# State tokens' block moved ahead of the last token block, three blocks unrolled as one sequence, and the first stage reordered

**Profiler page.** One profiled execution on the slowest core, in us unless ns is written; L12 is line 12 of the kernel. 1 busy time (PEld: TensorE's weight loads), 2 busy tenths in 40 slices (PEclk: granted clock), 3 DMA queues, 4 the chain that ended last, 5 costly groups with the idle time before them and its releaser, 6 DMA issues.

```text
span 1457.3 us, 20358 instructions
## 1 busy us (share of the span) xinstructions
PE 1434.8 (98%) x7840; PEld 1158.9 (80%) x7840; DVE 775.7 (53%) x1257; ACT 593.4 (41%) x1115; POOL 93.3 (6%) x79
## 2 busy tenths in 40 slices
PE   7899999999999999999999999999999999999998
PEld 5689777777777777777788888888888888888887
DVE  4874343434343433333666656566665656656565
ACT  7843232323233333333444444444444444444443
POOL 4632000001020000023000000000000000000000
PEclk9999999999999999999999999999999999999999
DMA  8542010102020202011211001010010101001000
GB/s 246 193 155 75 1 44 1 44 1 73 1 72 1 73 0 73 0 59 58 71 46 58 1 1 58 0 58 0 0 58 0 58 0 58 0 0 44 0 29 15
DMA packets 36865, 62.77 MB, mean 43 GB/s; under 512 B 4288, under 2 KB 27840, under 8 KB 33728
## 3 DMA queue, kind: packets, MB, share of 16 engines
q1 hardware_dynamic: 35520, 61.35, 12.5%
q10 hardware_dynamic: 1280, 0.52, 0.2%
HBM read 39.85 MB, written 22.02 MB: 42 GB/s over the span
## 4 chain that ended last, share of the span: by engine, by line
PE 91%; DVE 3%; issue 3%; ACT 1%; DMA 1%; POOL 1%; SPq 0%; DVEq 0%; POOLq 0%; ACTq 0%
PE bank L25 30%; PE bank L26 29%; PE bank L27 29%; PE bank L528 3%; DMA x_stage<-in_x_dram 1%; POOL x_sb L383 1%; DVE wcl L987 0%; DVE neg L1062 0%; DVE sum L934 0%; DVE g L1064 0%; DVE neg L1054 0%; ACT wch L799 0%; DVE abl L1004 0%; DVE ab L1002 0%; DVE max L914 0%
## 5 line engine op out<-in xcount | busy, mean ns | idle before, releaser
L859 ACT CAST gh<-g 128x512 fp32r<-128x512 f32 (+1 forms) x144 | 86.0, 597 | 310.8 <-DVE g L1064 310.8
L1002 DVE TENSOR_TENSOR ab<-ab,bank 128x512 f32<-128x512 f32 (+1 forms) x108 | 70.9, 657 | 249.1 <-PE bank L27 231.8
L1054 DVE SCALAR_TENSOR_TENSOR neg<-third,h 128x512 f32<-128x512 f32 (+1 forms) x144 | 95.4, 663 | 150.7 <-ACT third L864 150.6
L25 PE MATMUL bank<-abh,wo 128*128 128x512 f32 (+1 forms) x432 | 165.8, 384 | 0.5 <-DVE abl L1004 0.4
L26 PE MATMUL bank<-abl,wo 128*128 128x512 f32 (+1 forms) x432 | 163.2, 378 | 0.0
L27 PE MATMUL bank<-abh,wo 128*128 128x512 f32 (+1 forms) x432 | 162.9, 377 | 0.0
L25 PE MATMUL bank<-ath,swh 128*128 128x512 f32 x384 | 149.4, 389 | 0.0
L26 PE MATMUL bank<-atl,swh 128*128 128x512 f32 x384 | 149.4, 389 | 0.0
L27 PE MATMUL bank<-ath,swl 128*128 128x512 f32 x384 | 149.4, 389 | 0.0
L1048 DVE TENSOR_TENSOR gl<-g,gh 128x512 fp32r<-128x512 f32 (+1 forms) x144 | 95.4, 662 | 91.3 <-ACT gh L859 91.3
L812 ACT COPY ab<-bank 128x512 f32<-128x512 f32 (+1 forms) x108 | 61.0, 564 | 203.7 <-PE bank L27 182.1
(11 more groups left out here) (115 smaller groups left out, 2932.6 us busy)
## 6 DMA issues: line engine op xcount, KB each, us to landing
x_stage<-in_x_dram SPq DMA_DIRECT2D x32, 256.0 KB, 4.7
x_d<-y SPq DMA_DIRECT2D x8, 1024.0 KB, 5.0
x_raw<-x_d SPq DMA_DIRECT2D x8, 1024.0 KB, 6.3
out_dram<-y SPq DMA_DIRECT2D x8, 1024.0 KB, 4.6
at_d<-at SPq DMA_DIRECT2D x8, 512.0 KB, 4.1
at_raw<-at_d SPq DMA_DIRECT2D x8, 512.0 KB, 5.7
stage<-in_moe_w_in_dram SPq DMA_DIRECT2D x16, 256.0 KB, 4.3
stage<-in_moe_w_out_dram SPq DMA_DIRECT2D x16, 256.0 KB, 4.2
```

The costliest lines, as they stand in the source:

```text
L25: pe.matmul(out, w_hi, m_hi, start=first, stop=False)
L859: act.copy(gh[(f - 1) % 3][:, 0:n], g[(f - 1) % 2][:, 0:n]).then_inc(g_high, 1)
L1002: dve.tensor_tensor(ab[:, 0:n], ab[:, 0:n], hidden_bank(idx, f, 1)[:, 0:n], ALU.mult).then_inc(ab_done, 1)
L1054: dve.scalar_tensor_tensor(out=neg[s][:, 0:n], in0=third[s][:, 0:n], scalar=1.0, in1=h[s][:, 0:n], op0=ALU.subtract, op1=ALU.mult).then_in ...
```

**Old kernel.**

| what | value |
|---|---|
| median of 3 runs | 1457.88 us (1457.59 to 1458.42) |
| the profiled execution's own time | 1459.13 us |
| its span in the profile | 1457.3 us |
| PE busy | 1434.8 us, 98% of the span |
| DVE, ACT, POOL busy | 53%, 41%, 6% |
| chain that ended last | PE 91%, DVE 3%, issue 3%, DMA 1%, POOL 1% |

**Reference program.**

```python
# x: (8, 8, 512, 64), state: (8, 8, 32, 64): attention in both directions
scores = x @ state^T / 8;  a  = softmax over the 32 states;  xread = a @ state
scores2 = state @ x^T / 8; a2 = softmax over the 512 tokens; sread = a2 @ x
x1 = concat([xread, sread], tokens)        # 8 * (512 + 32) = 4352 rows of 512
y1 = ((x1 @ w_a) * (x1 @ w_b)) @ w_out     # d_ff 1536
h  = y1 @ moe2_w_in                        # d_ff 2048
out = (h - tanh(h)) @ moe2_w_out           # float32 throughout
```

**Modification.**

- The last three blocks of the second MLP (token block 6, the state tokens, token block 7, in this order; before: 6, 7, state tokens) are one unrolled sequence of 48 steps on PE, ACT and DVE. `hidden2` of the next block runs while `output2` of the last one is still under way. The state tokens have split inputs of their own (`xth`, `xtl`), and the splits for the next block stand between steps of the running one. The loops run one block less.
- The evacuation of a block stands after step 1 of the next one. In the last block each accumulator is evacuated as soon as it is complete, and stored by a transfer of its own (256 KB).
- Eight 128x128 matmuls of the identity are run ahead of the first transposes.
- ACT: for batch 1, both `exp_states(0, ...)` come ahead of the copies of its third and fourth x part.
- POOL: the rounding and the subtraction of `split_wo` are two functions. For weights 0 and 1 the rounding stands ahead of `normalise` and the subtraction right behind it, before `unstage`; pair 3 goes between the last two `normalise`. The loads of wo and wab are issued in another order.

```diff
+    WARM = 8
-        stage = sb(outer, "stage", [P, 2, 2 * BLK])
+        first = ExitStack()
+        stage = sb(first, "stage", [P, 2, 2 * BLK])
+        first.close()
+        xth = sb(outer, "xth", [P, KC, TAIL], F32R)
+        xtl = sb(outer, "xtl", [P, KC, TAIL], F32R)
+        LAST3 = [(NB - 2, BLK, (xh, xl), 0), (NB - 1, TAIL, (xth, xtl), F2), (NB, BLK, (xh, xl), 2 * F2)]
+        STEPS = [(block, f) for block in LAST3 for f in range(F2)]
 # SyncE
-                if i in (3, 5):
-                    load_wo((i - 3) // 2)
+                if i in (3, 4):
+                    load_wo(i - 3)
+                if i == B - 1:
+                    load_wo(2)
+                    load_wab(2)
                 if 1 < i < B:
                     store_at(i - 2)
-                if i in (7, 8):
-                    load_wab(i - 5)
-
-            load_wo(2)
+
             load_wo(3)
-            load_wab(4)
-            load_wab(5)
+            for c in range(3, NCH):
+                load_wab(c)
...
-            for b in range(B // 2):
+            for b in range(B):
                 sp.dma_start(out_v[b, S:T, :], y2[(b % 4) * NS:(b % 4 + 1) * NS, b // 4, :]).then_inc(y2_stored, 16)
-            sp.wait_ge(y2_stored, 16 * (NB + B))
+            last = out_v[B - 1, 0:S, :].rearrange("(q c) n -> q c n", c=QC)
+            for t in range(QC):
+                sp.wait_ge((y2_act, y2_dve)[t % 2], (NB - 1) * 2 + 2 + t // 2)
+                sp.dma_start(last[:, t, :], y2[:, t, :]).then_inc(y2_stored, 16)
+            sp.wait_ge(y2_stored, 16 * (NB - 1 + B + QC))
 # GpSimd
             for i in range(1, B - 1):
+                if i > 4:
+                    round_wo(i - 5)
                 normalise(i - 1)
+                if i > 4:
+                    wo_remainder(i - 5)
                 if i + 2 < B:
                     unstage(i + 2)
-                if i > 4:
-                    split_wo(i - 5)
...
             split_wo(2)
-            for i in range(B - 2, B):
-                normalise(i)
-            for k in range(3, F1 // 2):
+            normalise(B - 2)
+            split_wo(3)
+            normalise(B - 1)
+            for k in range(4, F1 // 2):
                 split_wo(k)
 # TensorE
             pe.wait_ge(ident_ready, 1)
+            for k in range(WARM):
+                pe.matmul(sr_ps[:, 0:P], ident[:, :], ident[:, :], start=True, stop=True)
...
-            mlp2_block(0, BLK)
-            with pe.Fori(1, NB) as blk:
-                mlp2_block(blk, BLK)
-            mlp2_block(NB, TAIL)
+            mlp2_block(0)
+            with pe.Fori(1, NB - 2) as blk:
+                mlp2_block(blk)
+            for j in range(len(STEPS) + 2):
+                if j < len(STEPS):
+                    (p, n, x, first_g), f = STEPS[j]
+                    hidden2(p, f, n, x, seamless=j > 0)
+                if j >= 2:
+                    (p, n, x, first_g), f = STEPS[j - 2]
+                    output2(p, f, n, first_g)
 # ScalarE, first stage
                 copy_x(i, 0)
                 copy_x(i, 1)
-                if i < 2:
-                    copy_state(i)
-                if i > 0:
+                if i == 0:
+                    copy_state(0)
+                else:
                     exp_states(i - 1, 0)
+                if i == 1:
+                    copy_state(1)
+                    exp_states(0, 1)
                 copy_x(i, 2)
                 copy_x(i, 3)
-                if i > 0:
+                if i > 1:
                     exp_states(i - 1, 1)
 # ScalarE, last three blocks (VectorE has the same order, with g_remainder, split_low)
+            for j in range(len(STEPS) + 1):
+                if j > 0:
+                    (p, n, x, first_g), f = STEPS[j - 1]
+                    round_g(p, f, n, first_g)
+                if j < len(STEPS):
+                    (p, n, x, first_g), f = STEPS[j]
+                    hidden2(p, f, n, seamless=j > 0)
+                    if p > NB - 2 and f == 1:
+                        evacuate2(p - 1, (BLK, TAIL)[p - (NB - 1)])
+                    if p == NB - 2 and 4 <= f < 4 + KC:
+                        split_high(NB - 1, TAIL, xth, (f - 4,))
+                    if p == NB - 1 and 2 <= f < 2 + KC:
+                        split_high(NB, BLK, xh, (f - 2,))
+            evacuate2(NB, BLK)
```

More of the change, by code:

```diff
@@ L327, in load_w2, with load_x2 @@
                 sp.dma_start(v[:, KC * P:W2], wo2_v[:, f, :]).then_inc(v_loaded[f % 2], 16)
-            def load_x2(blk, n):
-                if not (isinstance(blk, int) and blk == 0):
-                    sp.wait_ge(x2_low, blk * KC)
+            def load_x2(p, blk, n):
+                if not (isinstance(p, int) and p == 0):
+                    sp.wait_ge(x2_low, p * KC)
                 src = x2_d[blk:blk + 1, :, :] if isinstance(blk, int) else x2_d[bass.ds(blk, 1), :, :]
@@ L345, in _ @@
                     sp.wait_ge(y1_stored, 16 * 2)
-                    load_x2(0, BLK)
+                    load_x2(0, 0, BLK)
             for f in range(6, LATE + 2):
@@ L358, in store_y2 @@
                 sp.dma_start(dst[:, 0:S, :].rearrange("a (q c) n -> q (a c) n", c=QC), y2[:, :, :]).then_inc(y2_stored, 16)
-            with sp.Fori(0, NB - 1) as blk:
-                load_x2(blk + 1, BLK)
+            with sp.Fori(0, NB - 2) as blk:
+                load_x2(blk + 1, blk + 1, BLK)
                 store_y2(blk)
-            load_x2(NB, TAIL)
-            store_y2(NB - 1)
-            sp.wait_ge(y2_act, NB * 2 + 1)
-            for b in range(B // 2):
-                sp.dma_start(out_v[b, S:T, :], y2[(b % 4) * NS:(b % 4 + 1) * NS, b // 4, :]).then_inc(y2_stored, 16)
-            sp.wait_ge(y2_stored, 16 * (NB + B))
+            load_x2(NB - 1, NB, TAIL)
+            load_x2(NB, NB - 1, BLK)
+            store_y2(NB - 2)
+            sp.wait_ge(y2_act, (NB - 1) * 2 + 1)
+            sp.wait_ge(y2_dve, (NB - 1) * 2 + 1)
+            for b in range(B):
+                sp.dma_start(out_v[b, S:T, :], y2[(b % 4) * NS:(b % 4 + 1) * NS, b // 4, :]).then_inc(y2_stored, 16)
+            last = out_v[B - 1, 0:S, :].rearrange("(q c) n -> q c n", c=QC)
[3 more added lines that the diff above has]
+            sp.wait_ge(y2_stored, 16 * (NB - 1 + B + QC))
         @block.gpsimd
@@ L390, in normalise, with round_wo, wo_remainder @@
                                    ALU.mult).then_inc(a1_ready, 1)
-            def split_wo(k):
[L393 to L398, removed]
+            def round_wo(k):
+                pool.wait_ge(wo_loaded[k % 2], 16 * (k // 2 + 1))
+                pool.tensor_copy(wo1[:, 2 * k:2 * k + 2, 0, :],
+                                 stage[:, k % 2, :].rearrange("p (f n) -> p f n", f=2)).then_inc(wo_high, 1)
+            def wo_remainder(k):
+                pool.wait_ge(wo_high, k + 1)
+                fs = slice(2 * k, 2 * k + 2)
+                pool.tensor_tensor(wo1[:, fs, 1, :], stage[:, k % 2, :].rearrange("p (f n) -> p f n", f=2),
+                                   plain(wo1[:, fs, 0, :]), ALU.subtract).then_inc(wo_ready, 1)
+            def split_wo(k):
+                round_wo(k)
+                wo_remainder(k)
             for i in range(3):
@@ L646, in _ @@
                     output(idx, F1 - 1, n)
[L648 to L651, removed]
-                    else:
[L653 to L682, removed]
@@ new lines, in hidden2 @@
+            def hidden2(p, f, n, x, seamless=False):
+                if f < LATE:
+                    pe.wait_ge(v_ready, f + 1)
+                else:
+                    pe.wait_ge(late_ready, f + 1 - LATE)
+                if isinstance(p, int) and p == 0:
+                    pe.wait_ge(a_copied, F1 * (NB + 1) - 1)
+                    if f == 1:
+                        pe.wait_ge(ab_done, F1 * (NB + 1) - 1)
+                pe.wait_ge(tanh_ready, p * F2 + (f - 1 if seamless else max(f - 1, 0)))
+                t, c = w2(f)
+                for k in range(KC):
+                    if f == 0:
+                        pe.wait_ge(x2_low, p * KC + k + 1)
+                    cols = slice(k * P, (k + 1) * P)
+                    mm = split_product(pe, hid[f % 2][:, 0:n], (t[:, c, 0, cols], t[:, c, 1, cols]),
+                                       (x[0][:, k, 0:n], x[1][:, k, 0:n]), k == 0, k == KC - 1)
+                mm.then_inc(h_mm, 1)
@@ new lines, in output2 @@
+            def output2(p, f, n, first_g):
+                if f == 0:
+                    if isinstance(p, int) and p == 0:
+                        pe.wait_ge(y1_act, 2 * (NB + 1))
+                        pe.wait_ge(y1_dve, 2 * (NB + 1))
+                    else:
+                        evacuated = 2 * NB - 1 if isinstance(p, int) and p == NB else 2 * p
+                        pe.wait_ge(y2_act, evacuated)
+                        pe.wait_ge(y2_dve, evacuated)
+                pe.wait_ge(g_low, p * F2 + f + 1)
+                t, c = w2(f)
+                r = (first_g + f) % 3
```

(157 more changed lines are left out.)

**Effect.** Run time stayed within half a per cent, down by 0.41%.

The changed kernel takes 1452.2 us (1452.03 to 1453.3, 6 runs) against 1457.74 us (1456.35 to 1458.86, 6 runs): ratio 0.9959, 95% interval 0.9950 to 0.9969, 5.5 us less.

A forecast was written before the change was run, and what follows sets the result against it. PE, 98% busy from the first MLP on with unchanged matmuls, bounds the kernel; only waits, start and drain can give. Gains of 3.2, 1.3, 0.4 and 1.1 sum to 6.0 us, so 1451.9; predicted 1452.0 us, range 1449.8 to 1454.8.

The forecast's parts named there:

- The last blocks: End of the second MLP: fewer PE waits and turns between blocks and a shorter drain, together 3.2 us less.
- PE's waits: State tokens' block: waits for first and last gl and slow first matmuls, 2.2 us; turns between blocks, 0.4 us.
- the drain: Behind the last matmul: 4.5 us before, estimated 3.9 us with one evacuation and one 256 KB transfer.
- three turns between blocks: Last blocks: turns cost PE about 0.15 us each and three of them go, 0.4 us.
- slow case: Evacuations delay gh and gl by 2 us at two turns, moved subtractions hit DVE's chain: 1459.5 us; slower 0.02.
- the splits between the short steps: Last blocks: the moved splits fit into gaps of ACT, where PE has some 2 us of lead.
- The attention: A small DVE operation, 1.38 us beside POOL's subtraction instead of 0.17, and an earlier one are mostly freed: 1.3 us.
- The first MLP's start: Between 76 and 105 us PE idles 1.4 us, partly by such blocking, which is partly only moved: 0.4 us.
- The start: First stage: early matmuls may bring PE's fast rate sooner, reordered exponentials come about 0.7 us earlier: 1.1 us.
- the x parts, late at 16.7 us: Start: x parts arriving up to 16.7 us cap the gain there, put at 1.1 us.

**Why the prediction was right.**

The main cause of the 5.5 us is the last blocks. From the state products at about 150 us to the end, the three traces with the old last blocks take 1304.5 to 1304.7 us and the six with the changed ones 1301.4 to 1301.6, so running the three blocks as one sequence, with a full block last, gives 3.1 us. The medians agree as far as they can: the changed kernel takes 1452.2 us, and 1455.3 us with the last three blocks and the stores of before put back (on another chip, where the kernel before was 0.8 us slower). The other 2.4 us come from the first stage. How they divide is less sure: the eight early matmuls are worth 1.0 us by the medians when added alone to the kernel before (1456.71 us against 1457.68), and 2.7 us when taken out of the changed kernel (1454.88 us).

**The last blocks, forecast 3.2 us, measured 3.1.** The mechanism held; its two terms were off and their errors cancelled, which is luck. The forecast had 2.6 us for PE's waits and 0.6 us for the drain; the traces have 2.1 and 1.0. Of the waits, it counted those for the state tokens' first and last gl (the remainder that the output product needs), 0.64 and 1.11 us; it missed a third, 0.45 us, one output step ahead of the last. It also let three turns between blocks go at 0.15 us each. Only two go: the turn from block 5 to block 6 costs some 0.4 us in both traces, counted against the pace of 2.72 us for twelve matmuls. The one from block 6 to block 7 cost 0.4 us as well. So more was taken away than forecast, about 3.4 us, but 1.4 us came back: 0.3 us where the state tokens begin (no run tested its cause), and 1.06 us where block 7 begins (twelve matmuls in 3.66 us instead of 2.72, and 0.12 us behind them). DVE does its step 1 of block 7 before it empties the accumulator that PE's next output step writes. The forecast had late evacuations only in its slow case, at 2 us for each turn, and not as a term of the sum; how that case comes to 1459.5 us it does not say. The profile puts the wait down to "issue", which names nothing; with DVE's evacuation moved ahead of that step it was gone. That the splits between the short steps would cost nothing held: those steps take 2.82 us throughout.

**The drain.** It was 4.50 us from the last evacuation's start, with eight transfers of 64 KB whose issue alone took 1.77 us on each of two queues, and is 3.51 us with one evacuation and one 256 KB transfer behind it. The forecast's 3.9 us was an estimate without a working. In the trace before, transfers of 256 KB landed in 4.7 us (the median of the x parts, amid others); the four at the end of the changed kernel landed in 2.4 us.

**The attention, forecast 1.3 us, measured 0.6.** This is the term that was mis-sized. DVE's small operation, which had been held up by POOL's subtraction, does take 0.27 us instead of 1.38. But two things kept the gain small. Behind it the next step waits for PE and ACT (DVE waits 0.56 us for ACT's score copy at 65.8 us), so about 0.5 us of the 1.11 reached the chain. And POOL's rounding, moved ahead of the normalise, blocks another DVE operation on the chain (0.51 us; the subtraction had made it 0.65, and alone it takes 0.18). With the rounding moved into an earlier gap it took 0.18. The Trainium skill, SBUF — State Buffer, "Who interferes with whom", says that a DVE copy, cast or tensor_scalar can take the port pair that DVE shares with GpSimd, and that whoever comes second is blocked until the other ends. By that rule the trace agrees: the operation ends at 59.52 us, the rounding at 59.49.

**The first MLP's start, forecast 0.4 us, measured 0.4, and that is luck.** With the old order of POOL and of the weight loads put back in the changed kernel this stretch took 75.6 us, with the new order 76.2, with the old order in the kernel before 76.7. So the same order gave times 1.1 us apart, and no run shows why. The fourth subtraction now holds up a DVE operation on 32 columns there, 1.13 us instead of 0.18. The order of POOL and of the loads as a whole is worth 0.7 us by the medians (1452.88 against 1452.2).

**The start, forecast 1.1 us, measured 1.7 in the profile.** The direction and the reason held, and the size was too small. The early matmuls were worth 2.7 us in the changed kernel by the medians; but without them five of eleven runs took about 1453 us and six about 1455, so they do not cost the same in every run. In the kernel before they were worth 1.0 us, where the interval of the ratio, 0.9985 to 1.0004, holds 1. The order of the exponentials is worth 0.5 us by the medians. The forecast let the x parts, late at 16.7 us, cap the gain; in the traces they did not. With the whole changed first stage and the old last blocks POOL began to copy the last of these parts at 16.53 us, against 16.71 in the trace before, and the first normalise started at 20.61 us, 2.6 us earlier than before. The Trainium skill, TensorE: Matmul & The Clock Gate, "What's actually happening", says that the array is throttled by default and that activity releases the throttle. The durations of the sixteen score matmuls at about 11 us agree in the main: 1.09 us in six of the seven traces with the early matmuls, 1.96 us in two of the three without. Of the exceptions, one had early matmuls and took 1.96 us, since its clock had fallen again at 7.9 us. The other had none and took 1.09 us. So the early matmuls make the full rate at this point likelier, and do not ensure it.

The sum, 6.0 us against 5.5, came out close because the errors offset each other: too much for the attention (0.7), too little for the start (0.6 in the profile), and within the last blocks 0.5 too much and 0.4 too little. That gives the 5.8 us between the two traces.

**Why single medians misled on the way.** With the last blocks alone changed the kernel took 1456.72 us by the median, 1.3 us less than before, while its trace had all 3.1 us. With the early matmuls as well it took 1454.53 us, 2.2 us less than with the early matmuls alone. What can differ is the first stage. In the trace of that second kernel the clock fell to 0.50 from 67.8 to 71.2 us, where PE had been busy 0.45 to 0.65 of each microsecond, and the stretch took 1.5 us longer. And the profiled run of the first kernel was its shortest, with the score matmuls at the full rate. That its other runs had falls of the clock or a slower start is inferred from these traces; none of them was profiled.

**What to carry to other kernels.**

A block that is smaller than the others should not be last nor stand alone: its fill, its drain and its many small stores all lie on the end. When steps of two blocks are interleaved, look for the engine that must free an accumulator, and put that ahead of its next step, not behind it. To judge a change of 0.2%, cut both traces at common events and compare stretches, since here the start alone scattered by 2.5 us (normalise at 20.1 to 22.6 us) between traces with the same code for it. Look too at where the profiled run stands among the others: here it was the longest of its group twice and the shortest twice.

**What the runs showed of the hardware that was not expected.**

- PE's clock, once up, fell again in three of the seven traces with early matmuls: in two at 7.9 us, behind a wait of PE of 1.2 us (0.50 until 11.3 us in one, until 14.7 us in the other), and in one at 67.8 us, with PE about half busy and no wait over 0.97 us. Such a wait does not settle it: in two other traces PE waited 1.19 and 1.23 us at the same point and the clock stayed up. With the new order of the exponentials the normalise started at 20.1 and 20.6 us with the clock up, and at 21.5 and 22.6 us where it had fallen.
- Before PE's first change of level the granted clock reads 1.00 although its matmuls take double: 1.96 us for sixteen that take 1.09 us later. The durations tell the level there, the column does not.
- A rounding copy on POOL blocks a DVE operation as a subtraction does: 0.51 us instead of 0.18 for 32 columns.
